# Attention in half tiles of 64 queries, an earlier first MLP, and a second MLP in blocks of 512 tokens

## The diff under test

The window becomes 168 keys (8 global, 96 earlier, 64 own) for each half tile of 64 queries; two tiles make one step. Probabilities are transposed by even and odd keys, 84 rows each, and v lies two keys to a partition. The first up products stand in the last two steps of attention. g_ln is multiplied into w_out by GpSimd, which also makes every split of x. The second MLP takes 512 tokens at a time and gives each hidden block to the output product three blocks later, into four banks. No stage has a hardware loop any more.

```diff
--- before.py
+++ after.py
-    GLOB = 32
-    PREV = P - GLOB
-    REG = GLOB + P
-    WIN = PREV + REG
...
+    GLOB = 8
+    HALF = P // 2
+    BEFORE = (96, 32)
+    REG = GLOB + P
+    WIN = BEFORE[0] + GLOB + HALF
+    LOCAL_MAX = BEFORE[0] + 1
+    STEPS = UNITS // 2
+    PER_PAIR = TILES // 2
+    ROWS = WIN // 2
+    RING = 4
...
...
+    CT = 512
+    CGROUPS = TOK // CT
+    CPER = CT // GT
+    CTILES = CT // P
+    BLOCKS = CGROUPS * K2
+    LAG_D = 3
+    GRING = 4
...
@@ gpsimd @@
+            def split_out(n):
+                if n == 0:
+                    pool.wait_ge(vec_in, 32)
+                if n == 6:
+                    pool.wait_ge(pv_done, STEPS)
+                pool.wait_ge(wo_in[n * PARTS // K1], 16)
+                nc.gpsimd.tensor_scalar(wo_raw[:, n, :], wo_raw[:, n, :], gcol[:, n:n + 1], 1.0, ALU.mult, ALU.mult)\
+                    .then_inc(whi_done, 1)
+                splits[0] += 1
+                pool.wait_ge(whi_done, splits[0])
+                split(woh[:, n, :], wol[:, n, :], wo_raw[:, n, :], wo_ready)
...
+            def split_x(g, m):
+                toks = slice(GT * g, GT * (g + 1))
+                part = slice(GT * (g % CPER), GT * (g % CPER + 1))
+                ks = slice(2 * m, 2 * m + 2)
+                split(xh[:, g // CPER, ks, part], xl[:, ks, toks], xT[:, ks, toks], xs_ready)
...
+            IN_AT = {5: 0, 6: 1, 8: 2, 9: 3, 11: 4, 12: 5, 14: 6, 15: 7}
+            X_AT = 16
+            for m in range(STEPS):
+                normalise(m)
+                if m in IN_AT:
+                    split_in(IN_AT[m])
+                if X_AT <= m < X_AT + 2 * GROUPS // B:
+                    if m == X_AT:
+                        pool.wait_ge(x_ready, STEPS // B)
+                    split_x((m - X_AT) // 2, (m - X_AT) % 2)
+            for n in range(K1):
+                split_out(n)
+            pool.wait_ge(x_ready, STEPS)
+            for g in range(GROUPS // B, GROUPS):
+                for m in range(2):
+                    split_x(g, m)
+            for n in range(QUARTERS - 1):
+                split_w1(n)
+            for g in range(GROUPS):
+                pool.wait_ge(x2_evac, 2 * (g + 1))
+                for m in range(2):
+                    split_x(g, m)
+            pool.wait_ge(x2_done, 2 * GROUPS)
+            for f in range(K2):
+                split_w2(f)
+                if f == K2 // 2 - 1:
+                    split_w1(QUARTERS - 1)
@@ tensor @@
+            def scores(m):
+                u, i0 = divmod(2 * m, TILES)
+                par = u % 2
+                pe.wait_ge(qT_ready, m + 1)
+                pe.wait_ge(kT_ready, m + 1)
+                if m == 0:
+                    pe.wait_ge(zeros_ready, 1)
+                wait(pe, max_done, 2 * m)
+                for e in range(2):
+                    i = i0 + e
+                    for c in range(2):
+                        at0 = REG * (i + 1) - BEFORE[c]
+                        for j in range(2):
+                            dims = slice(D * j, D * (j + 1))
+                            last = nc.tensor.matmul(sps[e][j][HALF * c:HALF * (c + 1), :],
+                                                    qT[dims, par, P * i + HALF * c:P * i + HALF * (c + 1)],
+                                                    kT[dims, par, at0:at0 + WIN], start=True, stop=True)
+                last.then_inc(s_done, 1)
...
+            def transposes(m):
+                pe.wait_ge(pn_ready, m + 1)
+                wait(pe, p0_evac, m)
+                wait(pe, p1_evac, m)
+                for h, done in enumerate((t0_done, t1_done)):
+                    for e in range(2):
+                        for j in range(2):
+                            last = nc.tensor.transpose(ptps[h][0:ROWS, e, j, :], pr[:, (2 * m + e) % PR, j, h:WIN:2],
+                                                       ident[:, :])
+                    last.then_inc(done, 1)
...
+            def values(m):
+                u = m // PER_PAIR
+                par = u % 2
+                if m % PER_PAIR == 0:
+                    pe.wait_ge(v_in[par], 192 * (u // 2 + 1))
+                wait(pe, x_ready, m - 1)
+                pe.wait_ge(p0_evac, m + 1)
+                pe.wait_ge(p1_evac, m + 1)
+                for e in range(2):
+                    i = (2 * m + e) % TILES
+                    for c in range(2):
+                        cols = slice(HALF * c, HALF * (c + 1))
+                        for h, pT in enumerate((pT0, pT1)):
+                            for j in range(2):
+                                last = nc.tensor.matmul(ops[m % 2][D * j:D * (j + 1), e, cols],
+                                                        vw[c][0:ROWS, par, i, j, D * h:D * (h + 1)],
+                                                        pT[0:ROWS, m % 2, e, j, cols], start=(h == 0), stop=(h == 1))
+                last.then_inc(pv_done, 1)
...
+                scores(m)
+                if m >= 3:
+                    values(m - 3)
+                if m >= 2:
+                    transposes(m - 2)
+                if m == 0:
+                    qk_transposes(2)
+                elif m == 1:
+                    qk_transposes(3)
+                if m >= 1 and m + PER_PAIR < STEPS:
+                    qk_transposes(m + PER_PAIR)
+                if m == STEPS - 2:
+                    pe.wait_ge(qT_ready, STEPS)
+                    pe.wait_ge(kT_ready, STEPS)
+                    pe.wait_ge(wi_ready, 2 * KD)
+                    up(0, 0, parts=range(0, 2))
+                if m == STEPS - 1:
+                    up(0, 0, parts=range(2, 4))
+            values(STEPS - 3)
+            transposes(STEPS - 2)
+            pe.wait_ge(max_done, UNITS)
+            up(0, 1, parts=range(0, 2))
+            values(STEPS - 2)
+            transposes(STEPS - 1)
+            up(0, 1, parts=range(2, 4))
+            up(1, 0)
+            values(STEPS - 1)
+            pe.wait_ge(p0_evac, STEPS)
+            pe.wait_ge(p1_evac, STEPS)
+            ln_transposes(0, 0)
+            up(1, 1)
+            ln_transposes(0, 1)
+            pe.wait_ge(x_ready, STEPS)
+            pe.wait_ge(wo_ready, K1)
+            down(0)
...
+            def hidden(n):
+                g, f = divmod(n, K2)
+                if f == 0:
+                    pe.wait_ge(xs_ready, 2 * GROUPS + 2 * CPER * (g + 1))
+                if g == 0 and f % (K2 // QUARTERS) == 0:
+                    pe.wait_ge(w1_ready, 2 * (f // (K2 // QUARTERS) + 1))
+                wait(pe, gw_done, n - 3)
+                q, c = divmod(f, K2 // QUARTERS)
+                for kk in range(KD):
+                    hi, lo = xh[:, g, kk, :], xl[:, kk, CT * g:CT * (g + 1)]
+                    for w, x in ((w1h, hi), (w1h, lo), (w1l, hi)):
+                        last = nc.tensor.matmul(gps[n % 4], w[:, q, kk, P * c:P * (c + 1)], x,
+                                                start=(kk == 0 and w is w1h and x is hi),
+                                                stop=(kk == KD - 1 and w is w1l))
+                last.then_inc(g_done, 1)
...
+            def project(n):
+                g, f = divmod(n, K2)
+                pe.wait_ge(gl_ready, n + 1)
+                if g == 0:
+                    pe.wait_ge(w2_ready, f + 1)
+                if n == 0:
+                    pe.wait_ge(x2_evac, 2 * GROUPS)
+                for t in range(CTILES):
+                    if f == 0:
+                        wait(pe, ostg_ready, CTILES * (g - 1) + t + 1)
+                    for y, w in ((gh, w2h), (gh, w2l), (gl, w2h)):
+                        last = nc.tensor.matmul(ops2[t], y[n % GRING][:, P * t:P * (t + 1)], w[:, f, :],
+                                                start=(f == 0 and y is gh and w is w2h),
+                                                stop=(f == K2 - 1 and y is gl))
+                    if f == K2 - 1:
+                        last.then_inc(o_done, 1)
+                if f < K2 - 1:
+                    last.then_inc(d_done, 1)
...
+            ln_transposes(GROUPS - 1, 0)
+            pe.wait_ge(solu_done, 2 * GROUPS - 1)
+            hidden(0)
+            hidden(1)
+            ln_transposes(GROUPS - 1, 1)
+            down(GROUPS - 1)
+            pe.wait_ge(solu_done, 2 * GROUPS)
+            hidden(2)
+            for n in range(LAG_D, BLOCKS + LAG_D):
+                if n < BLOCKS:
+                    hidden(n)
+                project(n - LAG_D)
@@ vector @@
+            def maxes(n):
+                u, i = divmod(n, TILES)
+                dve.wait_ge(s_done, n // 2 + 1)
+                dve.wait_ge(bias_made, min(u, H // 2 - 1) + 1)
+                wait(dve, exp_done, n - RING + 1)
+                c0 = WIN if i == 0 else 0
+                for j in range(2):
+                    last = nc.vector.tensor_tensor_reduce(
+                        out=sb[:, n % RING, j, :], in0=sps[n % 2][j], in1=bias[:, 2 * u % H + j, c0:c0 + WIN],
```

(287 more changed lines are left out.)

594 lines of the change are left out of this document (214 added, 380 removed).

## The program it belongs to

```python
keep = is_global | is_local          # n_global = 8, n_local = 96
scores = scale * (q @ k.T) - slope[h] * dist
a = softmax(where(keep, scores, -1e9))
x = (a @ v) -> [1536, 512]
h = x @ w_in                         # 512 -> 1024
solu = h * softmax(h)
ln = (solu - mean) / sqrt(var + 1e-6) * g_ln
x = ln @ w_out                       # 1024 -> 512
h = x @ w1                           # 512 -> 2048
out = (max(h, 0) + alpha * min(h, 0)) @ w2
```

## Where the time went without the edit

| what | us |
|---|---|
| median of 3 runs | 566.71 (566.56 to 568.52) |
| profiled execution, time and span | 567.99, 566.2 |
| TensorE busy | 531.7 (94%) |
| VectorE, ScalarE, GpSimd busy | 337.0, 176.9, 138.2 |
| TensorE busy in 60 to 100 | 40.00 of 40 |
| ScalarE, VectorE, GpSimd busy in 60 to 100 | 37.37, 30.53, 32.07 |
| TensorE busy in 120 to 160, granted clock | 28.50 of 40, 0.87 |
| TensorE busy in 400 to 450 | 50.00 of 50 |

### Its profile

How to read it: one execution, slowest core, us unless ns; L and a number is a source line. 1 busy time by engine, 2 the same in 40 slices (tenths; PEclk the granted TensorE clock), 3 DMA queues, 4 the chain that set the end, 5 groups by cost and what they waited for, 6 DMA issues and landing times.

```text
span 566.2 us, 9737 instructions
## 1 busy us (share of the span) xinstructions
PE 531.7 (94%) x3528; PEld 467.4 (83%) x3528; DVE 337.0 (60%) x829; ACT 176.9 (31%) x450; POOL 138.2 (24%) x174
## 2 busy tenths in 40 slices
PE   3889999999459999999999899999999999999997
PEld 3767777767349899898999779989989989988986
DVE  3888777647998989797834915604703622630630
ACT  1689999952022222212214401101201201200200
POOL 4278778974940000000005900000000000000000
PEclk7799999999679999999999999999999999999999
DMA  9637776307000000001600000000000000000000
GB/s 165 152 89 161 166 162 178 90 3 296 0 1 0 1 2 1 0 0 43 254 1 1 0 20 20 2 19 19 0 19 19 0 19 19 0 17 20 0 0 37
DMA packets 55074, 28.23 MB, mean 50 GB/s; under 512 B 49408, under 2 KB 49408, under 8 KB 54528
## 3 DMA queue, kind: packets, MB, share of 16 engines
q1 hardware_dynamic: 54752, 27.81, 18.2%
q10 hardware_dynamic: 288, 0.00, 0.0%
HBM read 24.66 MB, written 3.15 MB: 49 GB/s over the span
## 4 chain that ended last, share of the span: by engine, by line
PE 83%; DVE 11%; issue 3%; ACT 2%; POOL 0%; DVEq 0%; ACTq 0%; POOLq 0%
PE bank L580 22%; PE bank L594 21%; PE bank L531 12%; PE bank L507 10%; PE bank L403 5%; PE bank L426 4%; PE bank L413 4%; DVE gl L1130 2%; DVE corr L1051 2%; PE bank L520 2%; PE bank L390 1%; ACT pr L625 1%; DVE rstd L1054 1%; DVE gw L1121 1%; DVE gw L1125 1%
## 5 line engine op out<-in xcount | busy, mean ns | idle before, releaser
L580 PE MATMUL bank<-x2h,w1h 128*128 128x256 f32 x384 | 108.9, 284 | 0.5 <-DVE gw L1125 0.5
L1121 DVE SCALAR_TENSOR_TENSOR gw<-bank,acol 128x512 f32<-128x512 f32 x48 | 33.2, 691 | 127.7 <-PE bank L580 126.9
L580 PE MATMUL bank<-x2h,w1l 128*128 128x256 f32 x384 | 108.7, 283 | 0.0
L580 PE MATMUL bank<-x2l,w1h 128*128 128x256 f32 x384 | 108.7, 283 | 0.0
L594 PE MATMUL bank<-w2h,gh 128*128 128x512 f32 x192 | 75.0, 391 | 2.2 <-DVE gl L1130 2.2
L594 PE MATMUL bank<-w2l,gh 128*128 128x512 f32 x192 | 74.8, 390 | 0.0
L594 PE MATMUL bank<-w2h,gl 128*128 128x512 f32 x192 | 74.7, 389 | 0.0
L580 PEld LDWEIGHTS bank<-x2h,w1h 128*128 128x128 f32 x384 | 73.7, 192 | 0.9 <-DVE gw L1125 0.7
L580 PEld LDWEIGHTS bank<-x2l,w1h 128*128 128x128 f32 x384 | 73.7, 192 | 0.2
L580 PEld LDWEIGHTS bank<-x2h,w1l 128*128 128x128 f32 x384 | 73.7, 192 | 0.0
L779 ACT ACTIVATE gh<-gw 128x512 fp32r<-128x512 f32 x48 | 30.3, 632 | 105.2 <-DVE gw L1125 105.2
(11 more groups left out here) (107 smaller groups left out, 953.7 us busy)
## 6 DMA issues: line engine op xcount, KB each, us to landing
w_raw<-in_moe_w_in SPq DMA_DIRECT2D x4, 1024.0 KB, 7.8
w_raw<-in_moe_w_out SPq DMA_DIRECT2D x4, 1024.0 KB, 9.3
qraw<-in_q SPq DMA_DIRECT2D x16, 192.0 KB, 4.5
kraw<-in_k SPq DMA_DIRECT2D x16, 192.0 KB, 4.8
vcur<-in_v SPq DMA_DIRECT2D x16, 192.0 KB, 2.9
out<-ostg SPq DMA_DIRECT2D x12, 256.0 KB, 2.0
wi_raw<-in_moe_w_in SPq DMA_DIRECT2D x4, 512.0 KB, 4.6
wo_raw<-in_moe_w_out SPq DMA_DIRECT2D x4, 512.0 KB, 4.4
```

Source lines behind the costliest of these rows:

```text
L580: last = nc.tensor.matmul(gps[fb % 4][:, GT * (f % 2):GT * (f % 2 + 1)], w[:, kk, P * f:P * (f + 1)], x[:, kk, :], start=(kk == 0 and w is ...
L1121: nc.vector.scalar_tensor_tensor(dst, src, 0.0, acol[:, 2 * fb:2 * fb + 2].unsqueeze(2).to_broadcast([P, 2, GT]), ALU.min, ALU.mult).then_ ...
```

## Measured

Run time stayed within half a per cent, up by 0.5%.

The changed kernel takes 570.47 us (569.59 to 571.88, 8 runs), beside 567.91 us (566.56 to 568.67, 8 runs) for the one before: a ratio of 1.005, 95% interval 1.0033 to 1.0066. It is half a per cent slower. The profiled execution has a span of 569.7 us, before 566.2 us.

What follows compares the result with a forecast made beforehand. TensorE was taken to bound nearly all of the kernel; 566.7 + 5 (attention) - 20 (up to the first down product) + 7 (GpSimd's splits) - 7 (second MLP) gave about 552 us, with 532 to 575 holding it 8 times in 10.

Steps and rivals of the forecast that it cites:

- Attention: Attention tiles: TensorE's products cost 0 to 0.7 us more each, most likely 0.1, about 5 us over 48 tiles.
- the ring of maxima, exponentials and inverses: In attention, this ring holds a tile near 2.1 us, so less work on the other engines wins nothing.
- The strongest way to the slower side: In attention, heads don't overlap and weight loads hold short value products: 34 us, ending about 580 us; slower 0.19.
- From attention to the first down product: Up products start in attention's last steps and normalisation follows at once, giving back about 20 us of 24 us idle.
- GpSimd's splits behind attention: GpSimd splits w_out, x and w1 after attention, slowing VectorE in the next groups: 7 us given back, an estimate.
- The second MLP: Second MLP: 1152 products of 256 columns become 576 of 512, 138 us become 131, a gain of 7 us.

## Looking back

### Why the prediction was wrong

It said 552 us, 15 us faster. The time was 570.47 us, 2.6 us slower. Four terms were summed; each is compared below with the same part of the profiled execution. The main cause that no gain was seen is a ring of waits in attention that the forecast didn't have: with one copy on ScalarE moved, and nothing else changed, the kernel took 548.01 us.

**Attention, +5 us forecast, +14.2 us measured to the last scores, 2.8 us of it up products that moved there: the step that failed.** The forecast looked for a loss in TensorE's shorter products (between 0 and 0.7 us a tile) and said that the ring of maxima, exponentials and inverses holds a tile near 2.1 us. Both were wrong. The products became cheaper: 1.45 us a tile for scores, values and transposes instead of 2.05 us. What rose was the pace, from 2.09 to 2.42 us a tile (4.84 us a step of two tiles), through another ring. TensorE works in this order: transposes of q and k for step m+3, then the scores of step m+1. The transposes write where q of step m+2 lies until ScalarE has copied it out, and ScalarE did this last in its step m, behind four exponentials that need the scores of step m. So the scores of one step waited for nearly the whole step before, and TensorE waited 20.0 us in all for that copy, by the profile. Where a new pair of heads began the same gap, 1.47 us there, is put down to no engine. With the copy of q moved to the front of ScalarE's step alone the kernel took 548.01 us and a step 3.57 us; with the transposes moved one step later on TensorE alone, 545.62 us. So the ring of maxima, exponentials and inverses doesn't hold a tile near 2.1 us, since 1.79 us a tile was reached with it in place. Without the ring through q attention would have been some 16 us shorter than before, by the starts of its first and last scores, and not 5 us longer. That 548 us lies near the forecast of 552 us is luck: this term was too high and the next two promised too much. The ring could be read from the code of the changed kernel: the wait for the copy, its place in ScalarE's loop and the place of the transposes ahead of the next scores all stand there. The forecast named one ring and didn't follow the others.

**The strongest way to the slower side was named wrongly too.** It was heads that don't overlap on the array and short value products held by their weight loads. A tile's scores took 0.39 us, where the forecast had 0.6 to 1.1 us, and its values 0.54 us, where it had 0.8 to 1.2 us. Score records of 64 rows, 64 columns out and 168 columns in came every 0.78 / 16 = 0.049 us; 256-column records before came every 0.87 / 4 = 0.217 us, which scaled to 168 columns is 0.142 us. So they came about three times as fast as one behind the other, an estimate by that scaling. The Trainium skill, TensorE: Matmul & The Clock Gate, Part 3 on packing small matmuls, says that products on different row and column groups of the array run concurrently; the trace agrees.

**From attention to the first down product, -20 us forecast, -13.5 us measured, 2.8 us of it only moved.** The mechanism was right: up products began in attention and the layer norm followed at once. But the size rested on 24 us of idle time, and the trace of the kernel before has 15.8 us there: waits of 8.5, 6.8 and 0.5 us. The 5 us that the forecast called idle ahead of 135.0 us were not: from 115.8 to 135.0 us TensorE was busy in 18.69 of 19.20 us. Of the 15.8 us, 7.7 us were left, waits of 2.3, 2.1 and 3.3 us for VectorE's softmax and layer norm, while GpSimd split w_out and x. Without the moved products this term gave 10.7 us, so in the sum it missed by 9.3 us, more than attention with 6.4 us.

**GpSimd's splits behind attention, +7 us forecast, +10.1 us measured from the first down product to the first hidden block.** GpSimd splits w1 and x into high and low parts while VectorE makes the layer norm. The mechanism was right, the size too small. Newton steps on one number per partition took 2.23 and 2.46 us beside GpSimd subtractions of 2.37 and 2.40 us, and 0.22 us alone. TensorE waited 5.8 us for the layer norm, and its products between the first down product and the first hidden block took 4.3 us longer, at a mean granted clock of 0.95 instead of 1.00. With three quarters of w1 split later, and nothing else changed, the time between these two products fell from 119.6 to 111.0 us and the kernel took 562.65 us. The Trainium skill, SBUF — State Buffer, "SBUF: two separate sides", says that VectorE operations with two SBUF inputs and GpSimd operations that read SBUF share one pair of ports, held for a whole instruction; the trace agrees, since a Newton step lasts as long as GpSimd's instruction beside it.

**The second MLP, -7 us forecast, -7.3 us measured from the first hidden block to the end.** Right, and by the reason given: fewer, longer products, 0.228 us for 512 columns where two of 256 took 0.24 us.

In sum +14.2 - 13.5 + 10.1 - 7.3 = +3.5 us of span. With both changes of order, and every product, tile and block of the change kept, the kernel took 535.05 us, 5.8% under the kernel before. The changed products and tiles were a gain; two orders of work hid it.

### What to carry to other kernels

When an operation is moved ahead in one engine's order to prefetch, follow its buffer back: who empties it, where that stands in the other engine's order, and whether what stands before it needs the product that waits behind the prefetch. If so, the two engines are locked into one ring, and the pace of a step is the sum of its parts, whatever each engine has to do. A count of TensorE's work is a bound from below only; list the rings with one buffer in them before trusting it. Put work that only fills an engine (weight splits here) beside stages in which the engine it disturbs has slack.

### What the runs showed that was not expected

- Float32 products of 64 rows by 64 columns overlapped about threefold, 0.049 us apart at 168 columns, weight loads included. Values in 32 short records took 1.08 us for two tiles, less than the 1.18 us of 16 longer ones (2 x 0.59 us).
- TensorE's idle time in early attention had a price of its own. The granted clock between 14.7 and 45 us was 0.66 in the kernel after and 0.91 with the copy of q first; at 29.68 us the scores of a step still took 1.33 us instead of 0.78 us. The steps that began with scores at 23.9, 29.6 and 36.0 us lasted 5.7, 6.3 and 5.5 us, later ones 4.9 us; with the copy of q first, scores took their short time from 23.2 us on, in the kernel after from 41.5 us on.

Windows of the kernel after and, second, of that with the copy of q first: start and end, length in us, busy time of TensorE, its weight loads, VectorE, ScalarE and GpSimd, granted clock, DMA share, GB/s.

```profile
14.70:45.00 30.30, 24.22 (x252) 17.73 (x252) 16.52 (x79) 14.74 (x61) 7.72 (x20) 0.66 0.51 119
```

```profile
14.70:45.00 30.30, 27.03 (x411) 21.41 (x413) 22.86 (x111) 21.44 (x85) 14.63 (x33) 0.91 0.73 176
```

With a mean of 0.66 the engine ran at the lower of its two levels (1.2 GHz of 2.4 GHz) for much of that stretch. It had been busy in 24.2 of 30.3 us there, with waits of 2.1 and 1.4 us before 22.8 and 28.6 us; in the faster order, busy in 27.0 us, it reached the higher level sooner.
